# Attention scores in 64x64 pieces: each half of a query tile against its own 168 keys, six transposes in place of eight

## The edit

Of a tile's 128 queries, the first 64 now see 64 early keys and 104 common ones (32 before the tile, the 8 global ones, 64 of the tile), the last 64 the same 104 and 64 late ones. Each pair of heads is scored in six matmuls of 64 query columns, with 168, 168, 104, 64, 64 and 104 keys, in place of two of 128 query columns with 232 keys. The two heads' edge parts lie side by side, so that one transpose turns both, and a pair has three transposes in place of four. The values of the edge keys are laid out by the host for this: attention times values takes, for each pair, two matmuls over 104 rows and 128 queries and four over 64 rows and 64 queries, in place of four over 104 or 128 rows and 128 queries. Bias, exp, normalising and the copy of the transposed probabilities cover 168, 168, 168 and 384 columns in place of 232, 232, 232 and 512. Tile 6 is worked like tile 0, with 128 keys. The loop over the two blocks with attention is written out for PE and ACT. The first attention and that of the later blocks use the same new helpers.

```diff
 KEYS = OLD + P
 QK = KEYS + P
+
+EDGE = P // 2
+BOTH = NEAR + GLOB
+SLOTS = EDGE + BOTH
...
-D_MID, D_FIRST, D_COLS = 0, KEYS, 2 * KEYS
+D_MID, D_FIRST, D_COLS = 0, SLOTS + BOTH, SLOTS + BOTH + P
...
+        def alone(ab, d):
+            return (BT * ab + d // 2) % TPB == 0
+        def width(ab, d):
+            return P if alone(ab, d) else SLOTS
+        def turned_width(ab, d):
+            return 2 * P if alone(ab, d) else 3 * P
+        def slots(ab, d, n):
+            return slice(n * width(ab, d), (n + 1) * width(ab, d))
+        def distances(ab, d, h):
+            at = D_FIRST if alone(ab, d) else D_MID + h * BOTH
+            return dist[:, at:at + width(ab, d)]
+        common_keys, early_keys, late_keys = slice(EDGE, EDGE + BOTH), slice(0, EDGE), slice(EDGE + BOTH, KEYS)
 ...
+            def score_pair(place, mine, ab, d, p):
+                def part(h, a, keys_cut, at):
+                    rows, asked = slice(DH * h, DH * h + DH), slice(KEYS + EDGE * a, KEYS + EDGE * a + EDGE)
+                    at += SLOTS * p
+                    return pe.matmul(place[EDGE * a:EDGE * a + EDGE, h, at:at + keys_cut.stop - keys_cut.start],
+                                     mine[rows, asked], mine[rows, keys_cut], start=True, stop=True)
+                if alone(ab, d):
+                    for h in range(2):
+                        rows = slice(DH * h, DH * h + DH)
+                        mm = pe.matmul(place[:, h, slots(ab, d, p)], mine[rows, KEYS:QK], mine[rows, OLD:KEYS], start=True, stop=True)
+                    return mm
+                part(0, 1, slice(EDGE, KEYS), 0)
+                part(1, 0, slice(0, EDGE + BOTH), 0)
+                part(0, 0, common_keys, 0)
+                part(1, 1, late_keys, 0)
+                part(0, 0, early_keys, BOTH)
+                return part(1, 1, common_keys, EDGE)
+            def turn_pair(place, rows, ab, d):
+                if alone(ab, d):
+                    for h in range(2):
+                        cut = slice(h * P, (h + 1) * P)
+                        mm = pe.transpose(place[:, cut], rows[:, cut], ident[:, :])
+                    return mm
+                pe.transpose(place[0:BOTH, 0:P], rows[:, 0:BOTH], ident[:, :])
+                pe.transpose(place[0:BOTH, P:2 * P], rows[:, SLOTS + EDGE:2 * SLOTS], ident[:, :])
+                return pe.transpose(place[:, 2 * P:3 * P], rows[:, BOTH:SLOTS + EDGE], ident[:, :])
+            def attend_double(place, turned, ab, d):
+                _, pair = double(ab, d)
+                for p in range(2):
+                    for h in range(2):
+                        cols = slice((2 * (pair + p) + h) * DH, (2 * (pair + p) + h + 1) * DH)
+                        rows = slice(0, P if alone(ab, d) else BOTH)
+                        mm = pe.matmul(place[DH * h:DH * h + DH, p * P:(p + 1) * P], vv[rows, 0, cols],
+                                       turned[p][rows, h * P:(h + 1) * P], start=True, stop=alone(ab, d))
+                    if alone(ab, d):
+                        continue
+                    for a in range(2):
+                        for h in range(2):
+                            rows, half = slice(EDGE * h, EDGE * h + EDGE), EDGE * a
+                            at = (pair + p) * P + a * DH
+                            mm = pe.matmul(place[DH * h:DH * h + DH, p * P + half:p * P + half + EDGE], vv[rows, 1, at:at + DH],
+                                           turned[p][rows, 2 * P + half:2 * P + half + EDGE], start=False, stop=(a == 1))
+                return mm
...
-                    for h in range(2):
-                        part = slice(DH * h, DH * h + DH)
-                        mine = keys[part, d // 2 % 2, pair + p]
-                        mm = pe.matmul(ps_w[:, h, KEYS * p:KEYS * (p + 1)], mine[:, KEYS:QK], mine[:, 0:KEYS], start=True, stop=True)
+                    mm = score_pair(ps_w, keys[:, d // 2 % 2, pair + p], ab, d, p)
...
-                for h in range(2):
-                    for j in range(2):
-                        rows, cols = (P, slice(0, P)) if j == 0 and i == 0 else (side_rows[j], side_cols[j])
-                        mm = pe.transpose(ps_o[0:rows, (2 * h + j) * P:(2 * h + j + 1) * P],
-                                          prob[:, i // 2 % 2, p, h, cols], ident[:, :])
-                mm.then_inc(prob_turned, 1)
+                turn_pair(ps_o, prob[:, i // 2 % 2, p, :], ab, i // 2).then_inc(prob_turned, 1)
...
-                for p in range(2):
-                    for h in range(2):
-                        for j in range(2):
-                            cols = slice((2 * (pair + p) + h) * DH, (2 * (pair + p) + h + 1) * DH)
-                            rows = slice(0, side_rows[j])
-                            mm = pe.matmul(ps_o[DH * h:DH * h + DH, p * P:(p + 1) * P], vv[rows, j, cols],
-                                           probT[rows, p, (2 * h + j) * P:(2 * h + j + 1) * P], start=(j == 0), stop=(j == 1))
-                mm.then_inc(attended, 2)
+                attend_double(ps_o, [probT[:, p, :] for p in range(2)], ab, d).then_inc(attended, 2)
...
-            with pe.Fori(0, BLOCKS - 1) as blk:
-                run_block(0, blk, True, "block", True, False)
+            for blk in range(BLOCKS - 1):
+                run_block(0, blk, True, "block", blk == 0, False)
...
-                act.activation(probT[:, p, :], ps_o[:, :], ACT.Copy).then_inc(probT_ready, 1)
+                cut = slice(0, turned_width(ab, i // 2))
+                act.activation(probT[:, p, cut], ps_o[:, cut], ACT.Copy).then_inc(probT_ready, 1)
...
-            with act.Fori(0, BLOCKS - 1) as blk:
+            for blk in range(BLOCKS - 1):
...
-                dve.tensor_tensor(dist[:, D_MID + GLOB:D_MID + KEYS], far_local, ahead, ALU.max)
-                dve.tensor_scalar(dist[:, D_MID:D_MID + GLOB], far_glob, nn[:, 1:2], None, ALU.max).then_inc(dist_ready, 1)
+                tail = NEAR - EDGE
+                for rows, at, keys_from, n in ((slice(0, P), 0, EDGE, tail), (slice(0, P), tail + GLOB, NEAR, EDGE),
+                                               (slice(0, EDGE), BOTH, 0, EDGE), (slice(EDGE, P), BOTH, NEAR + EDGE, EDGE)):
+                    cut = slice(keys_from, keys_from + n)
+                    dve.tensor_tensor(dist[rows, D_MID + at:D_MID + at + n], far_local[rows, cut], ahead[rows, cut], ALU.max)
+                chained(dve.tensor_scalar(dist[:, D_MID + tail:D_MID + tail + GLOB], far_glob, nn[:, 1:2], None, ALU.max))
+                dve.tensor_copy(dist[:, D_MID + SLOTS:D_MID + SLOTS + BOTH], dist[:, D_MID:D_MID + BOTH]).then_inc(dist_ready, 1)
...
-                        part = ps_w[:, h, KEYS * p:KEYS * (p + 1)]
-                        dve.tensor_tensor_reduce(out=part, in0=dist[:, at:at + KEYS], in1=part,
+                        part = ps_w[:, h, slots(ab, d, p)]
+                        dve.tensor_tensor_reduce(out=part, in0=distances(ab, d, h), in1=part,
...
-                    dve.tensor_tensor(prob[:, d % 2, :, h, :], ps_w[:, h, 0:2 * KEYS].rearrange("p (a j) -> p a j", a=2),
-                                      rden[:, :, h].unsqueeze(2).to_broadcast([P, 2, KEYS]), ALU.mult).then_inc(prob_ready, 2)
+                    dve.tensor_tensor(prob[:, d % 2, :, slots(ab, d, h)], ps_w[:, h, 0:2 * n].rearrange("p (a j) -> p a j", a=2),
+                                      rden[:, :, h].unsqueeze(2).to_broadcast([P, 2, n]),
+                                      ALU.mult).then_inc(prob_ready, 2)
...
-            qk[t, :, :, 0:GLOB] = k[batch, :, :, 0:GLOB]
-            qk[t, :, :, GLOB:OLD] = k[batch, :, :, at - NEAR:at]
-            vt[t, 0:GLOB, 0] = v[batch, 0:GLOB]
-            vt[t, GLOB:OLD, 0] = v[batch, at - NEAR:at]
+            qk[t, :, :, 0:NEAR] = k[batch, :, :, at - NEAR:at]
+            qk[t, :, :, NEAR:OLD] = k[batch, :, :, 0:GLOB]
+            vt[t, 0:NEAR - EDGE, 0] = v[batch, at - NEAR + EDGE:at]
+            vt[t, NEAR - EDGE:NEAR - EDGE + GLOB, 0] = v[batch, 0:GLOB]
+            vt[t, BOTH - EDGE:BOTH, 0] = v[batch, at:at + EDGE]
+            early = v[batch, at - NEAR:at - NEAR + EDGE].reshape(EDGE, PAIRS, 2, DH)
+            late = v[batch, at + EDGE:at + P].reshape(EDGE, PAIRS, 2, DH)
+            for h in range(2):
+                vt[t, EDGE * h:EDGE * h + EDGE, 1] = np.stack([early[:, :, h], late[:, :, h]], 2).reshape(EDGE, HEADS * DH)
```

More of the change, by code:

```diff
@@ L141, in build_program @@
             vv = sb("vv", [P, 2, HEADS * DH], F32, first)
-            prob = sb("prob", [P, 2, 2, 2, KEYS], F32, first)
-            probT = sb("probT", [P, 2, 4 * P], F32, first)
+            prob = sb("prob", [P, 2, 2, 2 * SLOTS], F32, first)
+            probT = sb("probT", [P, 2, 3 * P], F32, first)
             dist = sb("dist", [P, D_COLS], BF16, first)
@@ L179, in first_t, with first_place @@
         def first_t(i):
-            return ps_h[:, i % 2].rearrange("p (h j t) -> p h j t", h=2, j=2)
+            return ps_h[:, i % 2]
```

(57 more changed lines are left out.)

7 lines of the change are left out of this document (2 added, 5 removed).

## What the kernel has to compute

```python
# q, k, v: batch 2, 8 heads, 768 positions, head_dim 64; n_global 8, n_local 96; float32
scores = q @ k.T / sqrt(64)
rel = pos[:, None] - pos[None, :]
keep = (pos[None, :] < n_global) | ((rel >= 0) & (rel < n_local))
dist = where(is_global & ~is_local, n_local, abs(rel))
scores = where(keep, scores - slope[head] * dist, -1e9)
a = softmax(scores)                       # over the keys
x = (a @ v) as 1536 x 512
h = x @ w_in;  x = (max(h, 0) + alpha * min(h, 0)) @ w_out        # 512 -> 2048 -> 512
h = x @ w_in2
g = (a0 + a1 h + a2 h^2 + a3 h^3) / (1 + |b0| |h| + |b1| h^2 + 1e-6)
out = g @ w_out2
```

## The kernel as it stood

| | value |
|---|---|
| median of 3 runs | 619.54 us (619.43 to 619.58) |
| the profiled execution | 619.12 us, span 617.4 us |
| PE busy | 602.4 us (98%), 3048 matmuls |
| weight loads (PEld) busy | 488.0 us (79%) |
| DVE / ACT / POOL busy | 421.4 / 309.6 / 291.0 us |
| chain that ended last | PE 95%, DVE 1%, ACT 1% |
| granted PE clock | 0.999 |

### Its profile

How to read it: one execution, slowest core, us unless ns; L and a number is a source line. 1 busy time by engine, 2 the same in 40 slices (tenths; PEclk the granted TensorE clock), 3 DMA queues, 4 the chain that set the end, 5 groups by cost and what they waited for, 6 DMA issues and landing times.

```text
span 617.4 us, 9076 instructions
## 1 busy us (share of the span) xinstructions
PE 602.4 (98%) x3048; PEld 488.0 (79%) x3048; DVE 421.4 (68%) x657; ACT 309.6 (50%) x661; POOL 291.0 (47%) x244
## 2 busy tenths in 40 slices
PE   5999999999999999999999999999999999999996
PEld 3777777778778777788888888888888888888884
DVE  6946655553655556374545599888779888599884
ACT  5933443432344344221110488666588666687662
POOL 3589375000000000004444598887578677487672
PEclk9999999999999999999999999999999999999999
DMA  7574343110121010013322300000010000100001
GB/s 242 176 266 135 110 143 117 42 57 2 41 65 41 17 34 18 9 60 102 104 78 95 101 1 1 1 1 1 12 57 0 0 0 0 68 2 0 2 0 71
DMA packets 24980, 35.05 MB, mean 57 GB/s; under 512 B 1904, under 2 KB 16496, under 8 KB 24944
## 3 DMA queue, kind: packets, MB, share of 16 engines
q1 hardware_dynamic: 24656, 34.34, 17.0%
q10 hardware_dynamic: 288, 0.26, 0.1%
HBM read 31.45 MB, written 3.15 MB: 56 GB/s over the span
## 4 chain that ended last, share of the span: by engine, by line
PE 95%; DVE 1%; ACT 1%; DMA 1%; POOL 1%; issue 1%; POOLq 0%; DVEq 0%; ACTq 0%
PE ps_h L642 31%; PE ps_y L675 22%; PE ps_y L677 20%; PE ps_o L642 5%; PE ps_s L642 5%; PE ps_o L613 3%; PE ps_w L587 3%; PE ps_o L600 2%; PE ps_y L531 1%; PE ps_h L546 1%; DMA keys<-in_qk 1%; PE ps_h L573 1%; PE ps_o L560 1%; DVE prob L1036 1%; PE ps_s L560 0%
## 5 line engine op out<-in xcount | busy, mean ns | idle before, releaser
L642 PE MATMUL ps_h<-xy_hi,win_hi 128*128 (+1 forms) x280 | 111.8, 399 | 0.0
L1300 POOL TENSOR_TENSOR win_lo<-stage,win_hi 128x1024 fp32r<-128x1024 f32 x8 | 19.2, 2399 | 194.8 <-DVE win_hi L1088 194.8
L642 PE MATMUL ps_h<-xy_hi,win_lo 128*128 (+1 forms) x280 | 109.2, 390 | 0.0
L642 PE MATMUL ps_h<-xy_lo,win_hi 128*128 (+1 forms) x280 | 109.1, 390 | 0.0
L1112 DVE RECIPROCAL ps_h<-denom 128x512 f32<-128x512 f32 x24 | 80.6, 3360 | 17.2 <-POOL denom L1307 16.7
L1307 POOL TENSOR_TENSOR denom<-denom,q_abs 128x512 f32<-128x512 f32 x48 | 62.5, 1303 | 62.6 <-ACT denom L842 62.6
L822 ACT ACTIVATE g_hi<-g 128x512 fp32r<-128x512 f32 x48 | 30.2, 630 | 100.9 <-PE ps_y L675 62.0
L675 PE MATMUL ps_y<-g_hi,wout_hi 128*128 128x512 f32 x192 | 77.4, 403 | 0.4 <-ACT g_hi L822 0.4
L1096 DVE TENSOR_SCALAR g<-ps_h,alpha_sb 128x512 f32<-128x512 f32 x48 | 36.0, 751 | 58.9 <-PE ps_h L642 55.2
L675 PE MATMUL ps_y<-g_hi,wout_lo 128*128 128x512 f32 x192 | 74.9, 390 | 0.0
L677 PE MATMUL ps_y<-wout_hi,g_hi 128*128 128x512 f32 x192 | 74.8, 390 | 0.0
(11 more groups left out here) (140 smaller groups left out, 1193.2 us busy)
## 6 DMA issues: line engine op xcount, KB each, us to landing
keys<-in_qk SPq DMA_DIRECT2D x22, 360.0 KB, 3.9
vv<-in_vt SPq DMA_DIRECT2D x22, 256.0 KB, 3.1
stage<-in_w_in SPq DMA_DIRECT2D x8, 512.0 KB, 3.5
stage<-in_w_out SPq DMA_DIRECT2D x8, 512.0 KB, 3.7
out<-xy_raw SPq DMA_DIRECT2D x11, 256.0 KB, 2.2
xy_raw<-in_w_in SPq DMA_DIRECT2D x4, 512.0 KB, 5.4
xy_raw<-in_w_out SPq DMA_DIRECT2D x4, 512.0 KB, 6.3
xy_raw_lo<-in_w_in SPq DMA_DIRECT2D x4, 512.0 KB, 4.4
```

The costliest lines, as they stand in the source:

```text
L642: mm = pe.matmul(place, w[:, kc, cut], x[:, blk, kc, :], start=(kc == 0 and n == 0), stop=(kc == KC - 1 and n == 2))
L1300: pool.tensor_tensor(lo, raw, rounded, ALU.subtract).then_inc(w_ready, 1)
```

## A guess before measuring

It took TensorE to bound the blocks with the later attention (busy 113.65 of 114 us). About +0.4 us for each of 20 full doubles, less 1.8 us for tile 6, gave +6 us: 625.5 us, range 609 to 636.

## Timing with the edit

Change in run time: -0.74%.

The changed kernel takes 614.76 us (median of 5 runs; the kernel before: 619.43 us beside it), a ratio of 0.9926 with a 95% interval of 0.9914 to 0.9938. One of the five runs was in a slow state, at a granted clock of 0.561 and 992.82 us; the ratio is that of the other four, 614.01 to 615.70 us. The kernel is 4.7 us faster; the forecast was 625.5 us. A second set on another occasion gave 615.04 us against 619.22 us, 0.9933 (0.9919 to 0.9947).

The account below looks back on a forecast made before the run.

Parts of the forecast that it names:

- PE bounds the blocks: Blocks with the later attention: TensorE is busy 113.65 of 114 us, so changes to DVE and ACT are off the path.
- a matmul record keeps costing 68 ns: Scores and values of a full double: 24 records of 64 weight columns each, scores to 1.63 us (+0.65).
- +0.4 us for each full double: Chosen middle for 20 full doubles, between +1.0 us at 68 ns a record and a saving of 0.45 us.
- The 68 and 122 ns of the old records: Record costs before: values 68 ns with 64 weight columns, scores 122 ns with 128; cost said to follow weight columns too.
- the values rise to 1.63 us: Attention times values in a full double: 24 records at 68 ns, up from 1.08 us (+0.55).
- the other side: Four quarters load and stream at once: 0.45 us saved in each of 14 doubles, 609.5 us; faster given 0.36.
- tile 6 gives 1.8 us: Tile 6, two doubles: each drops 8 value records and four transposes, 2 x (0.54 + 0.35) = -1.8 us.
- The 0.35 us that it lists for a double: Four transposes on TensorE, listed at 0.35 us as part of what a double costs.
- the first attention loses up to 3 us: First attention, where TensorE and DVE share the path: six full doubles add about 3 us, after what DVE saves.

## Afterwards

### Why the prediction was wrong

It forecast 625.5 us, slower, and the kernel came to 614.76 us, faster by 4.7 us. The main cause of the gain is tile 6: with its 104 absent keys dropped, and nothing else changed, the kernel takes 2.4 us less than with the written-out loop alone (616.84 against 619.28 us). The narrower bias, exp and normalising are worth 0.8 us (618.61 against 619.41 us when done alone), all of it in the first attention. The full doubles give 0.12 us each, as measured over the eight of block 2; carried over to the six of block 1, that is an estimated 14 x 0.12 = 1.7 us. These sum to 4.9 us. In block 1 itself two traces of the changed kernel leave 0.6 and 0.2 us for the six, so the last term is the least sure.

- **That PE bounds the blocks and narrower DVE and ACT work does not count there**: right. With that work alone narrowed, the second of the two blocks with interleaved attention took 113.41 us as against 113.42.
- **That a matmul record keeps costing 68 ns, so that the scores rise from 0.98 to 1.63 us**: this is the step that failed, and the forecast of +0.4 us for each full double was chosen near it. The 24 records take 0.75 us, 31 ns each. The 68 and 122 ns of the old records are not prices of a record or of its weight columns, but streamed columns divided among two parts of the array. With the scores cut into twice as many 64x64 pieces and all 232 keys kept, 16 records took 0.95 us where 8 had taken 0.98. What counts is what the busiest quarter streams, 168 columns in place of 232. That the quarters work at the same time follows from the rows: the 24 records stream 2,688 columns, 672 in each quarter, and one after another at even the layers' pace (512 columns in 0.23 us, 0.45 ns each) they would take 1.2 us and not 0.75. The Trainium skill says in "TensorEngine Tiling (Array Packing)", under "Key Properties", that different tiles can load weights and multiply in parallel. The trace agrees: 0.75 us for what would take 1.2. By the Trainium skill, "TensorE: Matmul & The Clock Gate", under "LDWEIGHTS (loading the stationary operand)", a load takes the columns divided by 1.2, in ns; by that, 24 loads of 64 columns one after another would be an estimated 1.28 us. The load records of the trace last longer than its 53 ns, 0.13 us each, and all 24 lie within 0.67 us: by either figure the loads do not wait for each other.
- **That the values rise to 1.63 us because they have 24 records too**: they rose, to 1.49 us, but for another reason. They change between pieces of 128x64 and 64x64 three times inside a double, where they did not change before: 0.41 us, 0.14 us each. With the same matmuls ordered so that two of these changes are saved, the kernel took 609.08 us, 6.0 us less, and block 2 lost 0.32 us a double, 0.16 us a change. Is it the change or the nearness of matmuls that add to the same sum? A change of shape put between scores that add to no sum cost 0.17 to 0.20 us a double and made the kernel of before slower, 1.0039 of its time; and an order with the sums as far apart but one change more took 1.95 us for values and scores in place of 1.79. The Trainium skill says in "TensorEngine Tiling (Array Packing)", under "Key Properties", that changing the tiling mode drains TensorE; it gives no price. The runs show a price of 0.14 to 0.20 us, and not whether draining is what takes it.
- **That the other side is reached when four quarters work at once, at 0.45 us a double and 609.5 us**: the quarters do work at once, but that sum kept the values at 1.08 us. The changes of shape took back what it counted on. Scores -0.23, values +0.41 and transposes -0.22 us a double add up to -0.04. In six of the eight doubles of block 2 the scores follow the edges in the same shape, which saves one change (2.09 us for both, where 1.49 and 0.75 are 2.24): that makes about -0.15 us, and -0.12 was measured over the block.
- **That tile 6 gives 1.8 us**: too small by 0.6 to 0.8. It had left out that its scores stream 128 columns (0.65 in place of 0.98 us), and a transpose costs 0.11 us, not 0.088: the 0.35 us for four ends at the start of the layer matmul behind them, which holds the one after it 0.09 us longer than usual, so that four cost 0.44 us. (The 0.35 us that it lists for a double is that of one pair; a double had eight transposes.)
- **That the first attention loses up to 3 us**: it gains about 0.9 us (layer 1 begins at 34.36 in place of 35.26 us; at 34.53 in a second execution). DVE and ACT set its pace where it begins and ends, and they have less to do: with their work alone narrowed layer 1 began at 33.93, so the new matmuls took back some 0.4 us, not 3. In its middle the values wait for ACT's copy of the transposed probabilities and start 0.05 us after it ends.

### What to carry to other kernels

Price a sequence of small matmuls by the columns that the busiest part of the array streams plus the number of times the piece shape changes, not by the number of instructions. Put matmuls of one shape next to each other, across pairs and across steps, and check in the timeline that the second of two neighbours does not wait for another engine, for then nothing is saved: the same matmuls in another order were worth more (6.0 us) than the whole change (4.7 us). Before cutting pieces smaller, look for whole pieces of work that need not be done at all.

### What the runs showed of the hardware

- A change of piece shape on PE costs 0.14 to 0.20 us for these float32 matmuls at a granted clock of 1.00: two changes fewer in a double saved 0.32 us, and a scoring half in 64x64 and half in 64x128 pieces took 1.15 us, where either shape alone takes 0.95 to 0.98. The transposes, with 104 or 128 weight columns over 128 rows among the layers' 128x128, show no such price: three take 0.33 us more than none (57.41 to 57.97 us in the trace after, less the 0.23 us of a layer matmul).
- Matmuls for four quarters need not alternate to run side by side. Issued quarter by quarter, values and scores took 2.15 us in place of 2.09. Issued so that two quarters get theirs first, a scoring took 0.80 us in place of 0.75.
- Two groups of the same shape side by side save the change between them: values and scores took 1.79 us where apart they take 1.20 and 0.75. It is saved whichever quarters the second group begins in (1.85 us where apart 1.20 and 0.80), and it is not where that group waits for a copy on ACT.
